# Another order of small steps in a chunked recurrence with two expert layers

### What is the reference?

```python
for t in range(S):
    kt, vt, rt = (k[:, :, t], v[:, :, t], r[:, :, t])
    wt, at, bt = (w[:, :, t], a[:, :, t], b[:, :, t])
    y[:, :, t] = np.einsum('bhd,bhde->bhe', rt, state)
    Sa = np.einsum('bhde,bhe->bhd', state, at)
    state_decay = state * wt[:, :, None, :] - np.einsum('bhd,bhe->bhde', Sa, bt)
    state = state_decay + np.einsum('bhd,bhe->bhde', vt, kt)
...
x = y.transpose(0, 2, 1, 3).reshape(B * S, H * D)          # 3072 x 320
h = np.maximum(np.maximum(x @ w1, x @ w2), x @ w3)         # 3072 x 768
x = h @ w_out                                              # 3072 x 320
h = x @ w_in                                               # 3072 x 2048
sp = np.where(h > 20.0, h, np.log1p(np.exp(np.minimum(h, 20.0))))
return (h * np.tanh(sp)) @ w_out2                          # 3072 x 320
```

### What does the change do?

- The schedule's table is written anew, with "P" for a portion of the experts. Of the chain, the state's sum and its decay are two steps now (slots 5 and 7, one step in slot 4 before). kt moves from slot 14 to slot 13, right behind bt; its copies move from ScalarE to VectorE.
- The four parts of scale (two scans, two products with the decay) become five: slots 7, 9, 10, 11 and 13, where it was 9 to 12. In the loop the portion of a slot now stands ahead of the slot's scale part; it stood behind it.
- In step n VectorE makes the first inverse (t_b, xt_b) ahead of nf.
- The second up product of a unit goes to bank 6, the others stay in bank 5.
- s and s0 use 40 columns of weights in place of 64.
- The semaphores start at 0 and no longer at 1, so all thresholds fall by one; the weights' loads have three semaphores.
- The clearing of tiles on VectorE moves from ahead of the first product to the first seed step.

```diff
-        CHAIN = {0: "z", 2: "u", 4: "s", 5: "ru", 6: "y"}
-        NEXT = {8: "s0", 10: "ak", 12: "rv", 13: "bt", 14: "kt"}
-        SCALE = {9: 0, 10: 1, 11: 2, 12: 3}
-        FILLED = (1, 3, 5, 7, 9, 11, 13, 15)
+        SLOT = ("z", "P", "u", "P", "s", "sum ru P", "y", "decay P", "s0", "P", "ak", "P", "rv", "bt kt P", "", "P")
+        CHAIN, NEXT = ("z", "u", "s", "sum", "ru", "y", "decay"), ("s0", "ak", "rv", "bt", "kt")
+        SCALE = {7: 0, 9: 1, 10: 2, 11: 3, 13: 4}
+        FILLED = [i for i, steps in enumerate(SLOT) if "P" in steps.split()]
...
                     if g + 1 < NS:
                         run(kind, g + 1, k)
-                    if i in CHAIN and not (CHAIN[i] == "s" and last(g)):
-                        run(CHAIN[i], g, 0)
...
+                    for step in SLOT[i].split():
+                        if step in CHAIN and not (step in ("s", "sum", "decay") and last(g)):
+                            run(step, g, 0)
...
+                        if step in NEXT and g + 1 < NS and not (step == "s0" and last(g)):
+                            run(step, g + 1, 0)
+                        if step == "P" and u >= 0:
+                            for kind_, m, j in PORTIONS[(g % 2) * len(FILLED) + FILLED.index(i)]:
+                                run(kind_, u + (kind_ == "xs"), (m, j))
                     if i in SCALE and g + 2 < NS:
                         run("scale", g + 2, SCALE[i])
-                    if u >= 0:
...
-                        for kind_, m, j in PORTIONS[(g % 2) * len(FILLED) + FILLED.index(i)] if i in FILLED else ():
-                            run(kind_, u + (kind_ == "xs"), (m, j))
...
@@ TensorE
                 if kind == "kt":
-                    pe.wait_ge(e_rv, ONE + g + 1)
+                    pe.wait_ge(e_rv, g + 1)
                     turned(P_C, st[g % 2][:, 1, :, :]).then_inc(p_kt, 1)
...
-                        final = nc.tensor.matmul(pt(P_C)[HALF[h], pp, 0:D], tv[HALF[h], h, pp, :], eye[HALF[h], 0:D], start=True, stop=True)
+                        final = nc.tensor.matmul(pt(P_C)[USED[h], pp, 0:D], tv[HALF[h], h, pp, 0:D], eye[HALF[h], 0:D], start=True, stop=True)
...
                 if kind == "s":
-                    stacked(P_D, vu, D).then_inc(p_s, 1)
+                    stacked(P_D, vu, D, out=USED).then_inc(p_s, 1)
...
                 if kind == "up":
                     if m == 0:
-                        pe.wait_ge(e2, ONE + u * KT + KT)
-                    else:
-                        pe.wait_ge(m_g, ONE + u * M2 + m)
-                    in_halves(bank[P_UP][:, 0:NT], w_hi["w_in2"], w_lo["w_in2"], x2_hi, x2_lo, m).then_inc(p3, 1)
+                        pe.wait_ge(e2, u * KT + KT)
+                    elif m > 1:
+                        pe.wait_ge(m_g, u * M2 + (1 if m == 2 else m))
+                    in_halves(bank[up_bank(m)][:, 0:NT], w_hi["w_in2"], w_lo["w_in2"], x2_hi, x2_lo, m).then_inc(p3, 1)
...
@@ VectorE
                 if kind == "ready":
-                    clear()
                     dve.wait_ge(s_const, NC_FIRST)
+                if kind == "seed" and g == 0:
+                    clear()
...
                 if kind == "n":
-                    nc.vector.tensor_tensor(nf[:, :, :], pt(P_T), wide(lower), ALU.mult).then_inc(e_n, 1)
                     nc.vector.tensor_tensor(t_b[:, :, :], pt(P_T), wide(pair), ALU.mult).then_inc(pair_ok, 1)
...
                     nc.vector.tensor_tensor(xt_b[:, :, :], t_b[:, :, :], wide(eye_b), ALU.add).then_inc(x0_ok, 1)
+                    nc.vector.tensor_tensor(nf[:, :, :], pt(P_T), wide(lower), ALU.mult).then_inc(e_n, 1)
...
+                if kind == "kt":
+                    dve.wait_ge(p_kt, g + 1)
+                    for h in range(2):
+                        for par, rows in enumerate(HALF):
+                            final = nc.vector.tensor_copy(kb[HALF[h], h, par::2, 0:D], pt(P_C)[rows, h::2, 0:D])
+                    final.then_inc(e_kt, 1)
```

More of the change, by code:

```diff
@@ L36 @@
 HALF = [slice(r0, r0 + C) for r0 in HROWS]
+USED = [slice(r0, r0 + D) for r0 in HROWS]
 SCATS = 10
-ONE = 1
 def recurrence_and_experts(nc, a_in, bk, wdec, rv_in, vt_in, w1, w2, w3, wo1, wi2, wo2, out):
@@ L98, in recurrence_and_experts, with up_bank @@
         P_E = (5, 6, 7)
-        P_UP, P_DOWN = 5, (6, 7)
+        P_DOWN = (6, 7)
+        def up_bank(m):
+            return 6 if m == 1 else 5
         def pt(i):
@@ L193, in schedule @@
                 run(kind, 0, k)
-                if i in NEXT and NEXT[i] != "s0":
-                    run(NEXT[i], 0, 0)
+                for step in SLOT[i].split():
+                    if step in NEXT and step != "s0":
+                        run(step, 0, 0)
                 if i in SCALE:
@@ L202, in schedule @@
                         run(kind, g + 1, k)
-                    if i in CHAIN and not (CHAIN[i] == "s" and last(g)):
-                        run(CHAIN[i], g, 0)
[L205 to L208, removed]
+                    if (g, i) == (2, 0):
+                        run("xs", 0, 0)
+                    for step in SLOT[i].split():
+                        if step in CHAIN and not (step in ("s", "sum", "decay") and last(g)):
+                            run(step, g, 0)
+                        if step == "s" and last(g) and g + 1 < NS:
+                            run("wipe", g, 0)
+                        if step in NEXT and g + 1 < NS and not (step == "s0" and last(g)):
[3 more added lines that the diff above has]
+                                run(kind_, u + (kind_ == "xs"), (m, j))
                     if i in SCALE and g + 2 < NS:
                         run("scale", g + 2, SCALE[i])
-                    if u >= 0:
-                        if (g % 2, i, u) == (0, 0, 0):
-                            run("xs", 0, 0)
-                        for kind_, m, j in PORTIONS[(g % 2) * len(FILLED) + FILLED.index(i)] if i in FILLED else ():
-                            run(kind_, u + (kind_ == "xs"), (m, j))
-                    elif 1 <= i <= CUTS:
+                    if u < 0 and 1 <= i <= CUTS:
                         run("cut", 0, g * CUTS + i - 1)
@@ L243, in load_v @@
                 if g >= 1:
-                    sp.wait_ge(p_rv, ONE + g)
+                    sp.wait_ge(p_rv, g)
                 sp.dma_start(v[:, :, :], rv_in[g, :, 1]).then_inc(v_landed, 16)
@@ L253, in load_vt @@
                 if g >= 1:
-                    sp.wait_ge(p_z, ONE + g)
-                    sp.wait_ge(p_s, ONE + ends(g))
+                    sp.wait_ge(p_z, g)
+                    sp.wait_ge(p_s, ends(g))
                 for h, rr in enumerate(HALF):
@@ L285, in run @@
                     u = g // 2
[L286 to L289, removed]
+                    sp.wait_ge(e_y, g + 1)
+                    sp.wait_ge(p1, max(u - 1, 0) * 3 * M1)
+                    sp.wait_ge(xh_ok, max(u - 1, 0) * KT)
+                    sp.wait_ge(x_cut, max(u - 1, 0) * KT)
                     ys_b = ys[:, :, :].rearrange("p (b n) c -> p b n c", b=2)
@@ L313, in _ @@
             load_st(0)
+            load_r(0)
             load_v(0)
-            load_r(0)
             load_vt(0)
@@ L365, in scale @@
                 if part == 2:
-                    pool.wait_ge(st_landed[g % 2], ONE + 16 * (g // 2 + 1))
-                    pool.wait_ge(suf_ok, ONE + g + 1)
+                    pool.wait_ge(st_landed[g % 2], 16 * (g // 2 + 1))
+                    pool.wait_ge(suf_ok, g + 1)
                     pool.tensor_tensor(b, b, after, ALU.mult).then_inc(scaled, 1)
@@ L406, in _ @@
         def _(pe):
-            for counter in counters:
-                pe.sem_inc(counter, ONE)
             def tiles(bk, lhs, rhs, n=C, start="each", passes_on=False):
@@ L426, in _, with stacked @@
             STRAIGHT = [(pp, h) for pp in range(NPP) for h in range(2)]
-            def stacked(bk, sums, n, start="each"):
+            def stacked(bk, sums, n, start="each", out=HALF):
                 for pp, h in STRAIGHT:
                     fresh = start == "each" or (start == "first" and pp == 0)
-                    final = nc.tensor.matmul(pt(bk)[HALF[h], pp, 0:n], kb[:, h, pp, :], sums[:, h, pp, 0:n],
+                    m = out[h].stop - out[h].start
+                    final = nc.tensor.matmul(pt(bk)[out[h], pp, 0:n], kb[:, h, pp, 0:m], sums[:, h, pp, 0:n],
                                              start=fresh, stop=True, skip_group_check=start != "each")
@@ L450, in prepare @@
                 if kind == "n":
-                    pe.wait_ge(a_scaled, ONE + g + 1)
-                    pe.wait_ge(scaled, ONE + 2 * g + 1)
-                    pe.wait_ge(e_r, ONE + NN * g)
+                    pe.wait_ge(a_scaled, g + 1)
+                    pe.wait_ge(scaled, 2 * g + 1)
+                    pe.wait_ge(e_r, NN * g)
                     for pp, h in STRAIGHT:
@@ L457, in prepare @@
                 if kind == "seed":
-                    pe.wait_ge(x0_ok, ONE + g + 1)
```

(160 more changed lines are left out.)

79 lines of the change are left out of this document (38 added, 41 removed).

### What did one profiled run look like?

How to read it: one execution, slowest core, us unless ns; L and a number is a source line. 1 busy time by engine, 2 the same in 40 slices (tenths; PEclk the granted TensorE clock), 3 DMA queues, 4 the chain that set the end, 5 groups by cost and what they waited for, 6 DMA issues and landing times.

```text
span 1318.1 us, 47002 instructions
## 1 busy us (share of the span) xinstructions
PE 1233.2 (94%) x21600; PEld 1073.2 (81%) x21600; DVE 507.5 (39%) x869; ACT 439.9 (33%) x1032; POOL 135.1 (10%) x145
## 2 busy tenths in 40 slices
PE   3768999999999999999999999999999999999998
PEld 3667888988978988887888888897898888888787
DVE  4655423523523433433343342352352343432010
ACT  2553333323333333332333323423323333333211
POOL 5452100001000100000010000000100010000000
PEclk9879999999999999999999999999999999999999
DMA  7245111112110211220211211211111021100000
GB/s 233 57 128 178 51 30 52 41 38 63 42 36 28 62 44 31 58 62 19 59 55 25 60 34 41 61 41 36 51 39 53 23 61 49 34 23 6 6 11 11
DMA packets 73876, 66.90 MB, mean 51 GB/s; under 512 B 47888, under 2 KB 56848, under 8 KB 73296
## 3 DMA queue, kind: packets, MB, share of 16 engines
q1 hardware_dynamic: 73680, 63.89, 16.8%
HBM read 56.00 MB, written 3.93 MB: 45 GB/s over the span
## 4 chain that ended last, share of the span: by engine, by line
PE 90%; DVE 6%; ACT 2%; issue 1%; POOL 1%; DMA 0%; SPq 0%; ACTq 0%; DVEq 0%; POOLq 0%
PE bank L536 26%; PE bank L416 19%; PE bank L581 16%; PE bank L556 8%; PE bank L565 7%; PE bank L432 4%; PE bank L439 3%; PE bank L455 2%; PE bank L484 2%; PE bank L500 2%; DVE t_b L742 1%; DVE nf L731 1%; PE bank L445 1%; DVE t_b L732 1%; DVE xt_b L734 1%
## 5 line engine op out<-in xcount | busy, mean ns | idle before, releaser
L581 PE MATMUL bank<-w_out,gt 128*128 128x320 f32 x768 | 233.9, 432 | 0.0
L739 DVE TENSOR_TENSOR t_b<-bank,level 128x512 bf16<-128x512 f32 x120 | 82.3, 686 | 264.2 <-PE bank L416 264.2
L581 PEld LDWEIGHTS bank<-w_out,gt 128*128 128x128 f32 x768 | 133.2, 189 | 34.4
L536 PE MATMUL bank<-x_hi,w_in_hi 128*128 128x256 f32 x576 | 127.9, 330 | 12.8 <-ACT gt L671 11.9
L671 ACT ACTIVATE gt<-bank 128x256 f32<-128x256 f32 x192 | 73.7, 384 | 197.6 <-PE bank L536 197.3
L795 DVE TENSOR_TENSOR h_t<-bank,h_t 128x256 f32<-128x256 f32 x144 | 61.1, 424 | 181.3 <-PE bank L536 180.7
L603 ACT ACTIVATE x_b<-bank 128x512 bf16<-128x512 f32 x120 | 71.0, 592 | 175.8 <-PE bank L416 175.8
L536 PEld LDWEIGHTS bank<-x_hi,w_in_hi 128*128 128x128 f32 x576 | 85.4, 188 | 36.1 <-ACT gt L671 21.4
L556 PE MATMUL bank<-x_t,w_exp 128*128 128x256 f32 x432 | 112.0, 395 | 0.9 <-ACT gt L603 0.9
L565 PE MATMUL bank<-h_t,w_mid 128*128 128x256 f32 x432 | 98.2, 382 | 0.7 <-DVE h_t L795 0.7
L536 PE MATMUL bank<-x_hi,w_in_lo 128*128 128x256 f32 x576 | 98.8, 279 | 0.0
(11 more groups left out here) (109 smaller groups left out, 1981.0 us busy)
## 6 DMA issues: line engine op xcount, KB each, us to landing
st<-bk SPq DMA_DIRECT2D x24, 512.0 KB, 3.9
dec<-wdec SPq DMA_DIRECT2D x24, 260.0 KB, 2.9
ak<-a_in SPq DMA_DIRECT2D x48, 128.0 KB, 3.9
v<-rv_in SPq DMA_DIRECT2D x24, 256.0 KB, 2.7
r<-rv_in SPq DMA_DIRECT2D x24, 256.0 KB, 2.8
tv<-vt_in SPq DMA_DIRECT2D x48, 80.0 KB, 2.6
vu<-vt_in SPq DMA_DIRECT2D x48, 80.0 KB, 2.7
out<-gt SPq DMA_DIRECT2D x24, 160.0 KB, 1.9
```

Of the source, the lines that this page charges most:

```text
L536: final = nc.tensor.matmul(o, w[:, k, m * PB:(m + 1) * PB], x[:, k, :], start=(i == 0), stop=(i == len(parts) - 1))
L581: final = nc.tensor.matmul(bank[P_DOWN[t]][:, 0:DM], gt[:, at:at + PB], w_out2[:, m, :], start=(m == 0), stop=(m == M2 - 1))
L739: nc.vector.tensor_tensor(t_b[:, :, :], pt(P_T), wide(level_mask[x]), ALU.mult).then_inc(e_t, 1)
```

### How long did it take before?

| | before |
|---|---|
| time, median of 3 (lowest to highest) | 1318.13 us (1317.3 to 1318.81) |
| the profiled execution's own time | 1319.83 us |
| its span | 1318.1 us |
| TensorE busy | 1233.2 us, 94% |
| VectorE busy | 507.5 us, 39% |
| ScalarE busy | 439.9 us, 33% |
| GpSimd busy | 135.1 us, 10% |
| TensorE's share of the chain that ended last | 90% |
| VectorE's share of that chain | 6% |

### What happened to the run time?

New time over old: 1.0175, so slower.

The changed kernel takes 1341.73 us (median of 4, 1337.7 to 1343.85) against 1318.2 us of the kernel before (median of 4): a ratio of 1.0175, 95% interval 1.0149 to 1.0202. It is slower by 23.5 us. The profiled execution took 1340.36 us, its span is 1338.6 us (1318.1 before).

The account below looks back on a forecast made before the run. TensorE, busy 94% of the span and working in program order, was taken to bound the kernel. Added waits of 65 us less 36 us removed gave 29 us slower, about 1346 us, 8 times in 10 within 1329 to 1358.

Parts of the forecast that it names:

- The scans behind the portion: Slots 7 and 9, even iterations: scans start late, push masks of slots 8 and 10; 1.5 us twice in ten iterations, 30 us.
- kt right behind bt: Slot 13: waits 0.85 us for rv's emptying, plus 0.65 us uncovered between r and c; 1.5 us x 23 = 35 us.
- The first inverse made first: Step n, ahead of nf: saves one 0.69 us VectorE product out of each 0.8 us wait, about 15 of 16.5 us.
- The second up bank: Up products of the experts: removes nearly all of 10.9 us of TensorE waits.
- The 40-column weights: Steps s and s0: help only if weight loading limits the short products; 0 to 15 us, taken as 8.
- The start: Clearing of tiles moved later: saves about 2 us at the start.
- strongest case against itself: Idle VectorE mostly covers new waits, removed waits and full weight gain are had: 1291 us; faster was given 0.08.

### Why was the prediction right?

The forecast was 1346 us with a range of 1329 to 1358 us, as the sum of 65 us of new waits less 36 us of removed ones; the time is 1341.73 us against 1318.2. The main cause is as it was forecast: TensorE works through its program in order and is held up by VectorE at places where it was covered before. With the two changes of order undone (the scans ahead of the portion again, kt back one slot later) the kernel took 1282.4 us, so about 60 us of new waits stand against 37.5 us that the rest of the change saves. The sum was slightly off in itself: 1318 + 29 is 1347, and 24/64 of 1.1 us in two steps is 0.8 us and not 0.7, which makes the upper end of the weights' gain 18 us and not 15. Neither moves the outcome out of the range.

The two new orders show one by one in the length of an iteration, from its first product to the next one's (g = 14 and 15 in each trace):

| kernel | even iteration, us | odd iteration, us |
|---|---|---|
| before | 49.12 | 56.01 |
| changed | 52.28 | 54.97 |
| changed, scans ahead of the portion again | 49.62 | 54.94 |
| changed, kt one slot later again | 50.94 | 53.74 |
| changed, both undone | 48.35 | 53.71 |

The changed kernel loses in the even iterations alone; its odd iterations are 1.04 us shorter than before. kt's place costs 1.2 to 1.3 us in each iteration, the scans' order 2.6 to 2.7 us in the even ones, and the two add up.

- **The scans behind the portion (forecast 30 us).** VectorE runs its list in order too. With the scans listed behind an even iteration's portion, they start only after that portion's last maximum, and the mask for which TensorE waits comes after the scan. From step t, whose product VectorE masks, to step g, which needs the mask, TensorE took 782.40 - 779.86 = 2.54 us in slot 8 and 789.03 - 786.40 = 2.63 us in slot 10, where it took 1.25 and 1.32 us before; 2.6 us in ten iterations is 26 us. With the scans put back ahead of the portion, and nothing else, the kernel took 1313.07 us: 28.7 us less. In odd iterations the portion has no work for VectorE, and the scans are done while TensorE is in it.
- **kt right behind bt (forecast 35 us).** kt writes the bank from which VectorE is still emptying rv, so it waits; and it no longer stands between the products r and c, where it ran while VectorE made c's input. bt, kt and the stretch from r to c took 1.68 + 1.94 = 3.62 us against 0.41 + 1.95 = 2.36 us before: 1.26 us per iteration where 1.5 us had been forecast (0.85 for the wait, 0.65 for kt's length). The wait came as forecast: kt starts 0.86 us later behind bt than the next product did before. The second part was over-sized: from kt's start to the next product it is 0.41 us, not 0.66, since the end of its record overlaps that product, and the stretch from r to c is as long without kt as with it, 1.94 and 1.95 us. With kt alone put back one slot later the kernel took 1311.92 us, and with kt alone moved forward in the kernel before, its copies still on ScalarE, 1347.33 us instead of 1319.91; so it is the place that costs, not that VectorE makes the copies.
- **The first inverse made first (forecast 15 us).** From the first product of an iteration to the portion in slot 1 it took 3.02 us, before 3.62 us: 0.60 us in 21 iterations, 12.6 us. No wait of TensorE for the delayed nf shows in the steady stretch; ScalarE's copy of it, which step t needs, runs from 758.17 to 758.80, while TensorE is in the portion of slot 1 from 758.21 on.
- **The second up bank (forecast 10.9 us, under-sized).** The forecast took the idle time of the wait rows. The stretch of a unit's first three up products, from the first to the down product, took 813.43 - 810.49 = 2.94 us, and 797.45 - 793.03 = 4.42 us before: 1.48 us for 12 units, 17.8 us. The idle time of these two waits was 0.47 us each. A wait cost more than its row says: from the last group of one up product to the first of the next it took 794.72 - 793.73 = 0.99 us with the wait and 811.54 - 811.19 = 0.35 us without, 0.64 us more, and the group behind each wait took another 0.1 us.
- **The 40-column weights (forecast 8 us of at most 15, over-sized).** In step s the 32 products took 0.86 us from their start to the next step's and 1.06 us before, 4 us in 20 iterations. In step s0 they ended sooner too, but the mask was then the last to come: in an odd iteration t to g took 1.23 us in both kernels, now with 0.17 us of wait at its end. So the gain of s0 ended on a wait that the longer products had hidden.
- **The start (forecast 2 us).** The first product started at 9.93 us instead of 13.10, and the clearing that was moved behind it then held up the first mask for 2.53 us; the first expert product started at 113.88 us instead of 113.54. In these profiles nothing was gained, but 2 us cannot be read there: with kt put back, alone and together with the scans, all engines have the same schedule up to the first expert product, and it started at 109.86 and at 103.25 us, at a mean granted clock of 0.83 and 0.88.

In the steady stretch the terms give 26 + 26.5 - 12.6 - 17.8 - 4 = 18 us (1.26 us x 21 iterations for kt), against 20.2 us measured there. That the removed terms came out so close is luck: 36 us were forecast and 37.5 us measured with the two new orders undone, because the second up bank gave 7 us more than forecast and the first inverse and the weights together 6 us less. None of the removed terms was undone alone; their sizes are read from the two traces. The added ones were 5 us too high, 65 us forecast against about 60 us.

The forecast's strongest case against itself, 1291 us, had VectorE idle enough to cover the new waits. In the changed kernel VectorE was busy for only 40% of the span, but it was never its total that counted: with as much VectorE work (533.0 us busy, 532.5 in the changed kernel) in another order the kernel took 1282.4 us.

### What carries over to other kernels?

When an engine is the bottleneck and works in program order, look at a reorder as two lists: for each place where it waits for a helper engine, ask what the helper has listed just ahead of that piece. Slack work of the helper belongs at the beginning of a stretch in which the bottleneck needs nothing of it, not at its end. A small step that stands between a producer and its consumer runs in time that would pass anyway. Moved away, it costs its own length at the new place, here 0.41 us, since the stretch that it left gets no shorter (1.95 and 1.94 us), and any new wait on top, here 0.86 us.

### What did the runs show of the hardware?

- TensorE's idle time in a wait's row was smaller than what the wait cost. The four transposes of bt took 0.41 us when the next product followed; with kt's wait behind them kt starts 743.89 - 742.62 = 1.27 us after bt, 0.86 us later than that, and the row of the product says 0.61. The row of its weight load says 0.84, which is nearer. The Trainium skill, "Perfetto Trace Analysis", "Tensor Engine Instruction (MATMUL, LD_WEIGHTS)", says that the profiler computes the end of a product and does not observe it; this trace fits that, as bt is recorded with 0.66 us and the next product starts 0.41 us after it: 0.25 us of the record overlaps the next product, or hides as much of a wait.
- Fewer weight columns made the short float32 products of step s cheaper, but less than in proportion. Their weight loads are recorded with 138 ns each at 64 columns and 124 ns at 40; the products followed each other at 1.06 / 32 = 33 ns and then at 0.86 / 32 = 27 ns, 19% less for 37.5% fewer columns. The Trainium skill, "TensorE: Matmul & The Clock Gate", "LDWEIGHTS (loading the stationary operand)", has a load's time go with its columns alone, P / 1.2 ns for P columns. By an estimate from that figure the 24 columns are worth 20 ns and the loads take 53 and 33 ns; the rows show 14 ns of difference, between loads recorded much longer.

The weight loads of step s in the changed kernel (busy us, mean ns, idle before), whose row before had 22.3 us at 138 ns:

```profile
L433 PEld LDWEIGHTS bank<-vu,kb 128*40 128x40 f32 x704 | 15.7, 124 | 0.9
```
